# The attention's result goes from its tile to the network's input tile on chip

### Which function is being tuned?

```python
def _attn_ref(r, k, v, w, u):
    state = np.zeros((B, H, D, D))
    for t in range(S):
        cur = np.einsum('bhd,bhe->bhde', u[None] * kt, vt)
        y[:, :, t] = np.einsum('bhd,bhde->bhe', rt, state + cur)
        state = w[None, :, :, None] * state + np.einsum('bhd,bhe->bhde', kt, vt)
    return y

def _moe_ref(x, w_in, w_spatial, b_spatial, w_out):
    h = np.maximum(x @ w_in, 0.0)
    u, v = h[..., :512], h[..., 512:]
    v_n = (v - mean(v)) / np.sqrt(var(v) + 1e-06)
    v_s = np.einsum('ts,bsd->btd', w_spatial, v_n) + b_spatial[None, :, None]
    return (u * v_s) @ w_out

def reference(...):
    attn_out = _attn_ref(...)
    x = attn_out.transpose(0, 2, 1, 3).reshape(B, S, H * D)
    x = _moe_ref(x=x, **moe_kwargs)
    return _moe2_ref(x=x, **moe2_kwargs)
```

### Which lines change?

The result no longer goes to a DRAM tensor and back. Each unit is moved from `y` straight into `x_in`, in ten transfers: one for each of the eight heads, and two of them cut where the head's 48 features cross a boundary of 128 partitions. They are issued where the two stores were. `y_stored` now counts ten transfers a unit, and ScalarE's `split_x` waits for it directly. The transfers wait until the entry before has used the half of `x_in` that they write; the loads of `x_in` and their waits are gone.

```diff
-    x_loaded = [sem(f"x_loaded{h}") for h in range(2)]
...
-    y_pairs = y_d.rearrange("(h a d) t -> a d h t", a=2, d=D)
+    MOVES = [(f // (2 * D), f // D % 2, f % D, end - f, f // 128, f % 128)
+             for f, end in itertools.pairwise(sorted({*range(0, DM + 1, D), *range(0, DM + 1, 128)}))]
...
-        def store_y(n, k):
-            sp.wait_ge(y_ready, START + n + 1)
+        def move_y(m):
+
+            b, i = divmod(m, NC)
+            h = i // (NC // 2)
+            sp.wait_ge(y_ready, START + m + 1)
+            if b:
+                sp.wait_ge(xT_low, 2 * KX * (b - 1) + KX * (h + 1))
             sp.sem_inc(sp_held, 1)
-            for par in range(2):
-                sp.dma_start(y_pairs[par][:, :, bass.ds(n * C, C)],
-                             y[ROW[par]:ROW[par] + D, k, :, :]).then_inc(y_stored[k], 16)
-
-        def load_x(b, h):
-
-            for k in range(2):
-                units = b * (NC // 2) + ((2, 1)[k] if h == 0 else NC // 2)
-                sp.wait_ge(y_stored[k], START + 32 * units)
-                sp.sem_inc(sp_held, 1)
-            if b:
-                sp.wait_ge(xT_low, 2 * KX * b + (KX if h else -KX))
-            else:
-                sp.wait_ge(wtok_ready, 1)
-            sp.sem_inc(sp_held, 1)
-            sp.dma_start(x_in[:, :, h * HS:(h + 1) * HS], y_d.rearrange("(k p) t -> p k t", p=128)[
-                :, :, bass.ds(b * S + h * HS, HS)]).then_inc(x_loaded[h], 16)
+            for head, par, skip, rows, tile, at in MOVES:
+                sp.dma_start(x_in[at:at + rows, tile, i * C:(i + 1) * C],
+                             y[ROW[par] + skip:ROW[par] + skip + rows, m % 2, head, :]).then_inc(y_stored[m % 2], 16)
...
             load_kv(n + 2, k)
-            store_y(n, k)
-            if n == NC - 2:
-                load_x(0, 0)
-        load_x(0, 1)
+            move_y(n)
...
-                store_y(n - 1, 1 - k)
-                if i == 0:
-                    load_x(b, 1)
+                move_y(n - 1)
                 if not final(b) and has_next(b, i):
                     load_kv(n + 1, 1 - k)
...
             first(4)
-            load_x(b + 1, 0)
             store_x2(b, 0)
...
-            act.wait_ge(y_stored[k], START + 32 * pair)
+            act.wait_ge(y_stored[k], START + 16 * len(MOVES) * pair)
...
-            act.wait_ge(x_loaded[h], 16 * (b + 1))
+            for k in range(2):
+                units = b * (NC // 2) + ((2, 1)[k] if h == 0 else NC // 2)
+                act.wait_ge(y_stored[k], START + 16 * len(MOVES) * units)
```

More of the change, by code:

```diff
@@ L1 @@
+import itertools
 import concourse.bass as bass
@@ L66, in product, with attention_and_gating @@
     return last
-def attention_and_gating(nc, ctx, t, kr_d, kv_d, wu_d, mask_d, ident_d, w1_d, w2_d, bsp_d, conv_d, y_d, x2_d):
+def attention_and_gating(nc, ctx, t, kr_d, kv_d, wu_d, mask_d, ident_d, w1_d, w2_d, bsp_d, conv_d, x2_d):
     fp32 = mybir.dt.float32
@@ L1470, in program @@
     f32r = mybir.dt.float32r
-    y_d = nc.dram_tensor("attention_out", (DM, B * S), fp32, kind="Internal").ap()
     x2_d = nc.dram_tensor("first_out", (B - 1, 128, 2, KX, S), f32r, kind="Internal").ap()
@@ L1504, in program @@
             attention_and_gating(nc, part, t, kr_d, kv_d, wu_d, mask_d, ident_d, w1_d, w2_d, bsp_d, conv_d,
-                                 y_d, x2_d)
+                                 x2_d)
         with ExitStack() as part:
```

### What does the profiler show before the change?

The page is one execution under the profiler, slowest core; times in us unless marked ns, Lnnn a source line. Parts: engine busy times, 40 slices in busy tenths (PEclk is TensorE's granted clock), DMA queues, the critical chain, the costliest instruction groups (busy, mean ns, idle before and its releaser), DMA issues. The chain is left out here.

```text
span 681.5 us, 21972 instructions
## 1 busy us (share of the span) xinstructions
PE 635.9 (93%) x9456; PEld 601.2 (88%) x9456; DVE 448.1 (66%) x782; ACT 284.9 (42%) x619; POOL 239.8 (35%) x198
## 2 busy tenths in 40 slices
PE   4979888999899998998899899899999999999998
PEld 4979677998788897987899789798999999999997
DVE  6676588568758774767656734322787777777874
ACT  4254344222135121236212216433755755765664
POOL 3454424231116221225123102564345435433433
PEclk9585699999989998998989989999999999999999
DMA  7465521334311425231423200600504205200101
GB/s 242 141 189 170 141 66 40 89 104 137 101 29 39 162 71 165 66 101 40 135 58 109 84 19 30 253 2 1 140 1 128 80 1 134 75 1 1 71 0 70
DMA packets 34999, 59.44 MB, mean 87 GB/s; under 512 B 2912, under 2 KB 27616, under 8 KB 34912
## 3 DMA queue, kind: packets, MB, share of 16 engines
q1 hardware_dynamic: 30208, 51.11, 23.9%
q0 software_dynamic: 4704, 7.08, 4.1%
HBM read 41.66 MB, written 16.52 MB: 85 GB/s over the span
## 5 line engine op out<-in xcount | busy, mean ns | idle before, releaser
L1461 POOL TENSOR_TENSOR gated<-work,gated 128x383 fp32r<-128x383 f32 x64 | 77.2, 1225 | 117.9 <-ACT gated L1380 117.9
L64 PE MATMUL psum<-w,vn 128*128 128x384 f32 x576 | 110.4, 344 | 2.7 <-POOL vn L663 1.3
L64 PE MATMUL acc<-w,gated 128*128 128x384 f32 x576 | 106.1, 338 | 0.4 <-POOL gated L1461 0.4
L64 PEld LDWEIGHTS psum<-w,vn 128*128 128x128 f32 x576 | 100.3, 191 | 6.0 <-POOL vn L663 2.6
L64 PEld LDWEIGHTS acc<-w,gated 128*128 128x128 f32 x576 | 101.3, 188 | 0.8 <-POOL gated L1461 0.8
L967 PE MATMUL psum<-lev 48*64 48x32 f32 x3840 | 75.5, 232 | 15.9 <-issue 11.1
L967 PEld LDWEIGHTS psum<-lev 48*64 48x64 f32 x3840 | 70.1, 148 | 22.7 <-issue 22.6
L412 DVE COPY_PREDICATED blocks<-mask,psum 128x256 f32<-128x256 int32 x96 | 49.0, 510 | 52.9 <-ACT blocks L728 22.5
L728 ACT ACTIVATE gated<-work 128x384 fp32r<-128x384 f32 x32 | 16.8, 524 | 136.7 <-DVE work L517 133.7
L1430 DVE SCALAR_TENSOR_TENSOR work<-hidden,convw,work 128x383 f32<-128x383 f32 x64 | 62.9, 982 | 3.1 <-ACT work L1363 3.0
L64 PE MATMUL psum<-gated,w 128*128 128x384 f32 x288 | 62.2, 364 | 1.7 <-POOL gated L669 1.7
(11 more groups left out here) (86 smaller groups left out, 1003.1 us busy)
## 6 DMA issues: line engine op xcount, KB each, us to landing
kr<-in_kr SPq DMA_DIRECT2D x24, 448.0 KB, 4.0
kv<-in_kv SPq DMA_DIRECT2D x24, 416.0 KB, 3.7
w_raw<-in_w SPq DMA_DIRECT2D x10, 768.0 KB, 7.0
first_out<-x2s SPq DMA_DIRECT2D x18, 384.0 KB, 3.2
attention_out<-y SPq DMA_DIRECT2D x48, 96.0 KB, 2.3
x_in<-attention_out SPq DMA_DIRECT2D x8, 576.0 KB, 4.8
x_other<-first_out POOLq DMA_DIRECT2D x4, 1152.0 KB, 7.6
out_dram<-out SPq DMA_DIRECT2D x24, 192.0 KB, 2.0
```

The source lines that it names most:

```text
L64: last = pe.matmul(out, left(a, k), right(c, k), start=(first and k == ks[0] and n == 0), stop=(final and k == ks[-1] and n == 2))
L1461: pool.tensor_tensor(gated[:, g % 2, 1, lo:hi], work[:, g % 2, lo:hi], gated[:, g % 2, 0, lo:hi].bitcast(fp32), ALU.subtract).then_inc(g_l ...
```

### How fast was the old version?

| what | before |
|---|---|
| time, median of 3 runs | 688.21 us (681.32 to 688.23) |
| the profiled execution's own time | 683.3 us |
| its span | 681.5 us |
| mean granted TensorE clock | 0.945 |
| TensorE matmuls busy | 635.9 us, 93% |
| VectorE busy | 448.1 us, 66% |
| ScalarE busy | 284.9 us, 42% |
| GpSimd busy | 239.8 us, 35% |
| moved by DMA | 59.44 MB |
| HBM read, written | 41.66 MB, 16.52 MB |

### What happened to the run time?

The edit cost 2.9% of the run time.

The kernel with the change took 705.31 us (median of 4 runs, 704.26 to 709.9) against 687.89 us before (4 runs, 681.32 to 688.23): a ratio of 1.0289, 95% interval 1.0212 to 1.0367, so it is slower. Some executions of a kernel fall into a slower state: each median is over all executions, while each ratio compares the fast ones alone, so it is not quite the quotient of the medians (1.0253 here). The profiled execution's span went from 681.5 to 708.1 us.

A forecast was written before the change was run, and what follows sets the result against it. The prediction took TensorE, busy for 93% of the span, as the bound. At most 2.3 us come back and the later issues hide, a sum of -2 to +2 us: 687 us, range 678 to 698.

The forecast's parts named there:

- What the change shortens is already hidden: Store and load feeding the network's input: TensorE idled for that input only 2.3 us, so at most that comes back.
- 3.5 us more per unit: SyncE's queue: ten transfers take about 4.4 us to issue where two stores took 0.9.
- the 4.4 that the prediction gave the ten: SyncE's queue: issue time in us of a unit's ten transfers, at about 0.44 us per store.
- 84 us on a queue with idle time: SyncE's queue: extra issue time over 24 units at 3.5 us each, expected to fit into the queue's waits.
- the sum: Whole kernel: net effect of the change, put at -2 to +2 us.
- I expect that to hide too: Key loads while attention runs alone: they land in 4.0 us, a unit takes about 10, so later issue costs nothing.
- The way to the other side that it named: Weight piece behind the transfers comes 2 to 3 us late for ScalarE in five units: about 700 us; slower 0.23.

### Why was the prediction wrong?

The prediction was no change (687 us, 678 to 698); the kernel took 705.31 us, 1.0289 of the time before.

**The main cause.** The ten transfers hold SyncE's queue for 7.2 to 8.1 us a unit in the woven stage, where the attention's units run between the parts of the first network (the six units from 105 to 205 us), and the load of the next unit's keys and values (`kv`), which stands behind them, comes that much later. With the same ten transfers issued behind that load the kernel took 678.42 us, 0.9914 of the kernel before, where the change has 1.0289: taking the load out from behind them gives back the whole loss. The woven stage, in which 20.1 of the 26.6 us were lost, went from 357.6 to 327.6 us with it.

**How a late load becomes lost time.** GpSimd works in the order of its program. There it turns the keys of the next unit into `k_state`, and makes `vn`, the low part of the first network's normalised rows, which TensorE multiplies. Its timeline in the change, in the first entry (start us, us, operation, idle time before and what ended it), and that of TensorE beside it:

```profile
107.84 1.17 POOL L630 TENSOR_TENSOR kr<-kr,wu 112x512 f32<-112x512 f32 x1
117.27 1.13 POOL L622 TENSOR_TENSOR k_state<-kv,wtok 128x448 f32<-128x448 f32 x1 [8.26 <-DMA kv<-in_kv]
118.35 5.07 POOL L650 TENSOR_TENSOR vn<-v,vn 128x512 fp32r<-128x512 f32 x3
```

```profile
114.36 1.85 PE L66 MATMUL psum<-w,vn 128*128 128x384 f32 x9
120.21 0.94 PE L66 MATMUL psum<-w,vn 128*128 128x384 f32 x3 [4.00 <-POOL vn L650]
121.79 1.33 PE L66 MATMUL psum<-w,vn 128*128 128x384 f32 x3 [0.64 <-POOL vn L650]
123.48 1.33 PE L66 MATMUL psum<-w,vn 128*128 128x384 f32 x3 [0.35 <-POOL vn L650]
```

The `kv` load issued at 113.35 us brings `k_state` to 117.27, after 8.26 us in which GpSimd stood still. Behind it stand three `vn` tiles. ScalarE had done its part of the first at 113.10, TensorE needs it at 116.2, and TensorE waits 4.00 us. TensorE does not need `k_state` itself yet: its own unit's update comes at 128. With the load first, the same two operations run so:

```profile
108.42 1.12 POOL L623 TENSOR_TENSOR k_state<-kv,wtok 128x448 f32<-128x448 f32 x1
113.81 4.21 POOL L651 TENSOR_TENSOR vn<-v,vn 128x512 fp32r<-128x512 f32 x3 [4.26 <-ACT vn L716]
```

Here `vn` waits for ScalarE, not for `k_state`, until 113.81: between 109.5 and that lies the slack, about 4 us. With seven of the ten transfers in front of the load (684.62 us, 1.0028), `k_state` ended at 114.2 and `vn` began there, 2.5 us after ScalarE's part of its first tile (111.64), and TensorE waited for it 0.88 us: the slack was used up, at little cost yet. The Trainium skill, in "PSUM — Partial Sum Buffer", section "Engine vs sequencer instructions", says that GpSimd's queue is strict FIFO; the trace agrees, with `vn` starting right at the end of the late `k_state` in the change and with seven transfers in front.

**The idle time costs twice.** In the second entry of the woven stage the change took 116.70 us and the kernel with the load first 103.80, for the same products (stretch, its length, busy us of TensorE, its weight loads, VectorE, ScalarE and GpSimd, granted clock, DMA share, GB/s; the change first):

```profile
197.30:314.00 116.70, 107.04 (x2071) 96.78 (x2070) 80.59 (x145) 32.08 (x66) 31.47 (x26) 0.94 0.26 78
```

```profile
187.20:291.00 103.80, 99.92 (x2069) 91.27 (x2069) 74.93 (x144) 32.11 (x66) 30.21 (x26) 1.00 0.29 88
```

Of 12.9 us, 5.8 are idle time (9.66 against 3.88) and 7.1 are a longer busy time, at a granted clock of 0.94 in place of 1.00. With the load first TensorE had its full 2.4 GHz throughout. In the change it fell to 1.2 GHz (granted 0.50) in three stretches, 13.7 us in all, from about 206, 237 and 267 us; shortly before each it had stood idle (1.10 us until 205.4, 1.30 us for `vn` until 234.2, 1.48 us until 267.1). Nine products of one kind took 3.91 us at the first of these stretches and 2.25 us outside (`psum<-w,xT`, from 205.65 and from 215.38 us). If work at 1.2 GHz takes twice as long, the three stretches cost about 6.8 us, an estimate that fits the 7.1. That the idle time brought the clock down fits these rows, but was not tried by itself.

Point by point:

- "What the change shortens is already hidden." This was right: TensorE's wait for the input was 2.3 us before and 2.6 after. And with the load of values first the whole path is worth nothing: the way through DRAM took 676.87 us (0.9884 of the kernel before) and the way on chip 678.42 us (0.9914), with overlapping intervals. One result stays unexplained: with the same bytes in four transfers on chip, still in front of that load and holding it 2.6 to 3.4 us, the kernel took 676.56 us (0.9847).
- "3.5 us more per unit." Mis-sized: the load of values came 7.2 to 8.1 us after the first transfer where it had come 0.9 to 1.4 us after the first store (3.0 at an entry's first unit). The prediction priced a transfer from tile to tile by a store's 0.44 us; it measured 0.592 at the median, with gaps between, and ten in a row 6.2 to 8.0 us where two stores mostly took 0.8. The size mattered: with seven transfers in front, which hold the load 4.4 to 5.2 us, close to the 4.4 that the prediction gave the ten, the kernel took 684.62 us (1.0028).
- "84 us on a queue with idle time", put at nothing in the sum. This step failed: the later issues did not hide. Idle time of the queue says nothing of what stands behind in it. The prediction looked at the key and weight loads while the attention runs alone, and did not look at the one load that follows the transfers directly in the woven stage. The page before showed GpSimd already waiting 83.9 us for it in the whole span, and GpSimd's order of work put TensorE's `vn` behind that wait. "I expect that to hide too" was never worked out for it. Nor did it quite hold for the keys while the attention runs alone, for which it was said: VectorE waited 6.5 us for their load (0.9 before), and TensorE 9.4 us for what VectorE makes of them (4.2 before).
- The way to the other side that it named, weight pieces that come late for ScalarE in the first stage, gave a time near the measured one (about 700 us), but it is not the cause: 20.1 of the 26.6 us were lost in the woven stage, where no weight piece is loaded, and in the first stage ScalarE waited for weight pieces only 2.5 us (not at all before). The first stage did lose 5.8 us in the profile; as the unaltered first stage took 48.4 us in one profile and 52.0 in another, what of that is the order's is not settled. With the loads first in that stage too, TensorE's wait for the late keys fell from 9.4 to 3.6 us, and the kernel took 674.47 us (0.9888, interval 0.9844 to 0.9933), not clearly under the 678.42 without.

The Trainium skill says in "DMA: Bandwidth & Descriptors", section "Issuing engines are not separate DMA queues", that the sequencer's time to initiate a DMA is usually small relative to the DMA itself. One transfer here agrees, 0.592 us against 2.0 to landing; ten in one queue, 7.2 to 8.1 us, do not: there the sequencer's time is the longer.

### What carries over to other kernels?

Before cutting one transfer into many, multiply their number by the time to issue one on that queue, read from the trace for that kind of transfer, and look at what stands behind them in the queue: who waits for that load, and what stands behind the wait in that engine's own order. Put the load that someone waits for ahead of the transfers that nobody waits for yet; here that order took the change from 1.0289 to 0.9914 of the time before, and the kernel before, with its trip through DRAM, to 0.9884. A wait of an engine off the critical path may grow a long way at little cost and then cost sharply (GpSimd waited 83.9 us before; with seven transfers in front of the load it waited 146.7 us, at 1.0028 of the time before, and with ten 182.1 us, at 1.0289), so find the slack first.

### What did the runs show of the hardware that was not expected?

- To issue one transfer of a piece of up to 24 KB took a median of 0.592 us from tile to tile (the change) and 0.422 us from the tile to DRAM (the kernel before with its two stores cut into the same ten pieces). Four transfers from tile to tile with the bytes of those ten took 0.604 us each, so the number of transfers, and not their bytes, made up the hold.
- Late work on GpSimd also slowed VectorE. VectorE's timeline in the change, in the stretch in which GpSimd ran the late `k_state` and `vn`, and then with the load first, where its five operations (`lev`, made from the keys) met neither:

```profile
116.12 6.17 DVE L349 TENSOR_TENSOR lev<-kr,powers 112x512 f32<-112x512 f32 x5
```

```profile
118.95 3.08 DVE L350 TENSOR_TENSOR lev<-kr,powers 112x512 f32<-112x512 f32 x5
```

  The same five operations took 6.17 us and 3.08, and GpSimd's three `vn` 5.07 and 4.21. Over the whole kernel a `lev` operation took 713 ns before, 848 with the change and 712 with the load first. The Trainium skill, in "SBUF — State Buffer", section "SBUF: two separate sides", says that VectorE and GpSimd share a port pair under an exclusive lock, which a VectorE operation with two SBUF inputs takes too; the trace agrees, since the longer times stand where both ran at once. How much of the 20.1 us that the woven stage lost this makes was not tried by itself. By itself it is not enough: with the ten pieces stored to DRAM a `lev` operation took 869 ns, more than with the change, and yet the kernel took only 689.64 us (1.0108).
